# Four lower weight halves move from GpSimd to VectorE in the first step of a fused attention and MLP kernel

**Profile.** One profiled execution on the slowest core, in us unless ns is written; L12 is line 12 of the kernel. 1 busy time (PEld: TensorE's weight loads), 2 busy tenths in 40 slices (PEclk: granted clock), 3 DMA queues, 4 the chain that ended last, 5 costly groups with the idle time before them and its releaser, 6 DMA issues.

```text
span 947.9 us, 25383 instructions
## 1 busy us (share of the span) xinstructions
PE 912.9 (96%) x10960; PEld 836.3 (88%) x10960; DVE 686.9 (72%) x1211; ACT 524.2 (55%) x976; POOL 38.1 (4%) x66
## 2 busy tenths in 40 slices
PE   3589999999999999999999999999999999999997
PEld 3489999999999999999999998888888888888886
DVE  8878686686685765866855789876776867767765
ACT  4557746647646557456466766544544445445443
POOL 1251000000000000000000000000000000000000
PEclk8689999999999999999999999999999999999999
DMA  6453221221403212212004330010100100200000
GB/s 173 113 156 93 59 53 27 58 53 27 101 10 72 63 27 58 53 26 58 28 3 131 117 115 27 29 39 1 34 34 1 45 23 1 67 1 1 34 1 34
DMA packets 18682, 48.49 MB, mean 51 GB/s; under 512 B 2992, under 2 KB 6960, under 8 KB 18576
## 3 DMA queue, kind: packets, MB, share of 16 engines
q1 hardware_dynamic: 16480, 41.63, 16.1%
q0 software_dynamic: 1616, 4.89, 1.8%
q10 hardware_dynamic: 480, 0.40, 0.2%
HBM read 36.29 MB, written 9.44 MB: 48 GB/s over the span
## 4 chain that ended last, share of the span: by engine, by line
PE 87%; DVE 4%; ACT 3%; DMA 3%; issue 2%; POOL 0%; DVEq 0%; ACTq 0%; POOLq 0%; SPq 0%
PE psum L1620 21%; PE psum L1627 20%; PE psum L1538 19%; PE psum L1551 18%; PE psum L1311 3%; DMA x_raw<-x_y 2%; PE psum L1272 1%; PE psum L1388 1%; DVE faded L938 1%; PE psum L1353 1%; DVE state L941 1%; ACT arena L517 1%; ACT arena L519 1%; PE psum L1346 1%; DMA arena<-r_channels_dram 1%
## 5 line engine op out<-in xcount | busy, mean ns | idle before, releaser
L1538 PE MATMUL psum<-x_all,w_split 128*128 128x384 f32 x1152 | 226.6, 340 | 5.6 <-DVE x_all L953 3.9
L1551 PE MATMUL psum<-g_all,w_split 128*128 128x384 f32 x1152 | 224.5, 338 | 0.0
L1538 PEld LDWEIGHTS psum<-x_all,w_split 128*128 128x128 f32 x1152 | 201.0, 189 | 9.5 <-issue 7.5
L1551 PEld LDWEIGHTS psum<-g_all,w_split 128*128 128x128 f32 x1152 | 199.8, 188 | 2.4
L626 ACT ACTIVATE g_all<-eg 128x384 fp32r<-128x384 f32 x128 | 67.2, 525 | 110.3 <-DVE eg L1083 110.1
L1083 DVE SCALAR_TENSOR_TENSOR eg<-eg,psum 128x384 f32<-128x384 f32 x128 | 71.1, 555 | 77.1 <-ACT eg L596 77.0
L1005 DVE TENSOR_TENSOR gate<-expo,psum 128x512 f32<-128x512 f32 x96 | 65.8, 685 | 74.8 <-ACT expo L606 74.7
L606 ACT ACTIVATE expo<-psum 128x512 f32<-128x512 f32 x96 | 57.3, 597 | 101.2 <-PE psum L1620 100.4
L1620 PE MATMUL psum<-x_even,w_split 128*128 128x512 f32 x432 | 104.8, 395 | 0.0
L1088 DVE TENSOR_TENSOR g_all<-eg,g_all 128x384 fp32r<-128x384 f32 x128 | 72.0, 563 | 43.2 <-ACT g_all L626 42.6
L1620 PE MATMUL psum<-x_all,w_split 128*128 128x512 f32 x384 | 99.1, 390 | 0.0
(11 more groups left out here) (140 smaller groups left out, 1184.5 us busy)
## 6 DMA issues: line engine op xcount, KB each, us to landing
v_sb<-v_tokens_dram SPq DMA_DIRECT2D x8, 576.0 KB, 4.5
x_scratch<-x_y SPq DMA_DIRECT2D x8, 576.0 KB, 4.2
x<-x_scratch SPq DMA_DIRECT2D x6, 768.0 KB, 5.3
arena<-w_channels_dram SPq DMA_DIRECT2D x14, 288.0 KB, 5.5
arena<-k_channels_dram SPq DMA_DIRECT2D x14, 288.0 KB, 4.6
arena<-r_channels_dram SPq DMA_DIRECT2D x14, 288.0 KB, 4.7
x_y<-weights_dram SPq DMA_DIRECT2D x8, 384.0 KB, 3.5
w_place<-weights_dram SPq DMA_DIRECT2D x8, 384.0 KB, 3.5
```

Source lines behind the costliest of these rows:

```text
L1538: mm = pe.matmul(hidden(f), w_tile(f, lo, m * P), xx, start=n == 0, stop=n == 3 * KT - 1)
L1551: mm = pe.matmul(acc(to, m), w_tile(f, lo, (KT + m) * P), gg, start=f == 0 and n == 0, stop=f == NF - 1 and n == 2)
```

**Old kernel.**

| | us |
|---|---|
| median of three runs | 948.71 (948.1 to 949.83) |
| the profiled execution | 950.05 |
| its span in the profile | 947.9 |
| TensorE busy | 912.9 (96%) |
| VectorE busy | 686.9 (72%) |
| ScalarE busy | 524.2 (55%) |
| GpSimd busy | 38.1 (4%) |
| TensorE, share of the chain that ended last | 87% |

**Computes.**

```python
for t in range(S):
    cur = einsum('bhd,bhe->bhde', u * k[t], v[t])
    y[t] = einsum('bhd,bhde->bhe', r[t], state + cur)
    state = w[t] * state + einsum('bhd,bhe->bhde', k[t], v[t])
h = x @ w_in
g = where(h > 0, h, exp(min(h, 0)) - 1)
x = g @ w_out                       # MLP1
h = x @ w_in2
out = (h / (1 + exp(-1.702 * h))) @ w_out2
```

**Change tried.** VectorE makes lower halves 5 to 8 within step 1; GpSimd keeps 0 and 1 and still issues the loads. Where GpSimd made a half in four pieces of 192 columns, VectorE makes it in one operation of 768.

```diff
--- before.py
+++ after.py
@@ -36,7 +36,7 @@
 KK, WW, KT_AT = 0, 5, 6
 R_AT, Q_AT = (2, 4), (1, 3)
 
-POOL_FIRST, DVE_FIRST, POOL_LAST = 2, 5, 9
+POOL_FIRST, DVE_FIRST = 2, 5
 
 
 N_UK, N_LEV, N_UPD, N_PICK, N_TREE = 10, 12, 12, 6, 6
@@ -487,15 +487,12 @@
                 pool.wait_ge(xlo_first, KT)
                 pool.wait_ge(wlo_done, DVE_FIRST)
                 load(6)
-                w1_low(DVE_FIRST)
                 pool.wait_ge(wlo_done, DVE_FIRST + 1)
                 load(7)
                 pool.wait_ge(lev_done, lev(1, 0, 1))
                 load(8)
                 load(9)
                 for f in range(DVE_FIRST + 1, NF - TURNS):
-                    if f < POOL_LAST:
-                        w1_low(f)
                     pool.wait_ge(wlo_done, f + 1)
                     load(f + TURNS)
                 with pool.Fori(1, STEPS) as i:
@@ -1103,7 +1100,7 @@
 
                 def w1_low(f):
                     dve.wait_ge(whi_done, f + 1)
-                    if f in (POOL_FIRST, POOL_LAST):
+                    if f == POOL_FIRST:
                         dve.wait_ge(wlo_done, f)
                     at = 2 * f * WF
                     dve.tensor_tensor(w_split[:, at + WF:at + 2 * WF], w1_raw[f],
@@ -1116,6 +1113,7 @@
                             for f in fs:
                                 w1_low(f)
 
+                    lower(5)
                     for f in range(2, 2 + s):
                         whole(g, f)
                     gated(g, 2 + s)
@@ -1129,13 +1127,15 @@
                     grow_k(i, 3)
                     gate_lo(g, 4 + s)
                     pick(i, 4)
+                    lower(6)
                     gated(g, 5 + s)
                     grow_r(i, 4)
                     gate_lo(g, 5 + s)
                     grow_k(i, 4)
                     pick(i, 8)
+                    lower(7)
                     whole(g, 6 + s)
-                    lower(9)
+                    lower(8, 9)
                     grow_r(i, 5)
                     gated(g, 7 + s)
                     grow_k(i, 5)
```

**After the run.** About level: a run takes 0.27% more time than it did.

| | before | changed |
|---|---|---|
| median of 22 runs each, us | 949.28 (947.59 to 951.36) | 951.9 (949.04 to 954.25) |
| span of the profiled execution, us | 947.9 | 950.0 |
| VectorE busy, us | 686.9 | 689.0 |
| GpSimd busy, us | 38.1 | 24.9 |

The changed kernel is slower: the ratio is 1.0027, with a 95% interval of 1.0019 to 1.0036. Of some 949 us that is 2.6 us, between 1.8 and 3.4.

The account below looks back on a forecast made before the run. The prediction took TensorE as nearly always busy in step 1 and full later, so lost time stays lost. The later update's +3.2 us less 0.6 gave 2.6 us: 951.3 us, 8 times in 10 between 948.8 and 953.2.

Parts of the forecast that it names:

- The early gain: Step 1, before level 2: without GpSimd's 2 to 4 us operations, level 2 starts about 0.6 us earlier.
- The lower half 5 fits into idle time of VectorE: Step 1, VectorE: lower half 5 fits into an idle 1.1 us before the third gate.
- Lower half 6 ends at 73.8 us: Step 1, VectorE behind level 2's pick: 73.8 us instead of GpSimd's 64.5, delaying load 10, whose piece reaches ScalarE about 77.5.
- load 11 behind lower half 7: Step 1: its piece comes at about 82.5 us and holds the ELU of tile 7 to 83.3, against 80.5.
- The update of k for level 5: Step 1, VectorE: ends at 85.7 to 86.1 us, against 82.98; level 5 loses about 2.4 us net of the early gain.
- The sum: Whole kernel: 3.2 us for the later update, less 0.6 at level 2, gives 2.6 us slower.
- VectorE's four operations: Step 1: VectorE gains four operations of 0.95 us; lower halves 8 and 9 both stand before the fifth update of r.
- The other side: Step 1: loads land early enough, VectorE's idle places take the four halves, only 0.6 us at level 2 remains: 948.1 us.

**Why the prediction was right.**

The main cause of the slower time is that the raw weight pieces 7, 10 and 11 are loaded later (issued at 60.96, 73.17 and 77.97 us, before at 55.46, 64.83 and 68.25). The change moved the lower halves that free their places to a later point in VectorE's order, and ScalarE, which must make the high half of such a piece before the next ELU, waits 2.4 to 2.7 us for each. With the changed order kept and the three pieces in places of their own, loaded at about the times of before, the kernel took 948.49 us; the changed kernel on the same chip took 950.64 and the kernel before 948.57. Holding the loads back in the kernel before, with nothing added on VectorE, gave 952.24 us against 948.62.

- *The early gain: without GpSimd's subtractions beside it, VectorE's update for level 2 is about 0.6 us earlier.* Right. The wait before level 2 went from 1.26 to 0.74 us, 0.52 less (0.43 us was left of it in another profile of the changed kernel). The update of r took 1.75 us instead of 1.97 and the gate's subtraction behind it 0.55 instead of 0.95. The Trainium skill, SBUF — State Buffer, section "Who interferes with whom", says that a VectorE instruction with two SBUF inputs contends with a GpSimd instruction that reads SBUF; the trace agrees, with those two durations.
- *The lower half 5 fits into idle time of VectorE.* Right: it took 0.95 us from 59.71, and the gate behind it still waited 0.24 us for ScalarE.
- *Lower half 6 ends at 73.8 us, load 10 behind it reaches ScalarE at about 77.5 us, load 11 behind lower half 7 at 82.5.* Right, within 0.3 us. The profile of the changed kernel shows 72.88, 76.59 and 81.89 us, but its step 1 began 0.82 us earlier than that of the kernel before (level 1 at 57.90 instead of 58.72), from whose times the prediction was made; moved by 0.82 us they are 73.70, 77.41 and 82.71. Load 11 itself took 3.90 us, longer than the 3.4 us that the prediction took from a row of other loads.
- *The update of k for level 5 ends at 85.7 to 86.1 us, so level 5 loses about 2.4 us net.* Right. The end was 85.13, or 85.95 when moved by the same 0.82 us: counted from level 1 it came 2.97 us later than before. Level 5 took up 0.41 us of that, since it had begun 0.51 us after the update's end before and began 0.10 after it now. From level 1 to level 5 the kernel takes 2.56 us more.
- *The sum: 3.2 us for the later update, less 0.6 for the early gain, is 2.6.* The total was met, by luck in its two terms. The prediction's own times make the update 2.7 to 3.1 us later (85.7 to 86.1 against 82.98), not 3.2, and 2.97 was measured. And the early gain is not what comes off: it was spent before level 3. What came off was the slack of 0.41 us before level 5, which the prediction called hardly any.
- *VectorE's four operations are part of the price.* This was the weak term. They are not free: with the loads early, level 5 still waits 0.72 us, for VectorE, and from level 1 to the end that kernel is 0.6 us behind the kernel before in its profile (889.8 against 889.2 us, the changed kernel 892.1). But the time was 0.9994 of before (0.998 to 1.0009), so such a rest is not shown by the times. Four such operations added to the kernel before, where GpSimd's work stays, took 951.29 us against 948.62; so VectorE's work on top of GpSimd's costs, and an exchange of one for the other costs little or nothing, as far as these runs can tell.
- *What the sum left out:* load 7, which waits for lower half 5. It came 5.5 us later than before (60.96 instead of 55.46 us); ScalarE waited 2.54 us for it, and level 3 then 0.70, more than the 0.52 gained before level 2. Another 0.48 us were lost behind step 1, where the first units wait 0.80 us for the new tokens instead of 0.32; the kernel with early loads waits 0.80 us there too, so this is not from the loads.
- *The other side, that the loads land in time and only the gain at level 2 remains, 948.1 us:* that is nearly what the kernel with own places and spread loads does, 948.49 us; its condition failed with the shared places.

Open is a pause of TensorE within level 2 in the two kernels that have places of their own for all three pieces (1.47 us with loads 6 to 11 issued close together, 0.43 with them spread), at the same matmul in both and where the program has no wait. With the loads close together the kernel took 950.88 us against 948.62 (ratio 1.0014, 0.9998 to 1.0029), although no piece kept ScalarE waiting over 0.2 us. Whether it comes from the loads was not tried apart.

**What to carry to other kernels.**

Before moving a small operation to another engine, list what its completion releases. Here the cost was not the engine time of the moved subtractions but the transfers that waited for their buffers. In this kernel the move cost no time that the runs can show once the buffers it frees no longer gated a load that an in-order engine needs next; a place of its own for each gated load did it, with the loads spread out.

**What the runs showed of the hardware that was not expected.**

A wait of about 2.2 us on TensorE cost more in one execution than in another. In one profile of the changed kernel the wait before level 5 was 2.19 us and the granted clock stayed at 1.00; nine matmuls behind it took 1.84 us (the row of the stretch has its length, then busy time of TensorE, its weight loads, VectorE, ScalarE and GpSimd with instructions, granted clock, DMA share, GB/s):

```profile
86.04 1.84 PE L1551 MATMUL psum<-g_all,w_split 128*128 128x384 f32 x9
...
86.00:88.00 2.00, 2.00 (x19) 1.97 (x12) 2.00 (x4) 1.89 (x5) 0.54 (x1) 1.00 0.04 8
```

In another profile of the same kernel the wait was 2.15 us, the granted clock was then 0.57 and 0.58 in the next two stretches of 2 us, so that most of that time went by at the lower of the clock's two levels (1.2 GHz, against 2.4), and the same nine matmuls took 3.25 us, 1.41 us more. With the loads held back in the kernel before, a wait of 2.45 us had the same sequel, with a stretch at 0.50 and nine matmuls in 3.25 us. The Trainium skill, TensorE: Matmul & The Clock Gate, section "What's actually happening", says that TensorE is throttled by default and that activity releases the throttle; the traces agree in that the clock fell right behind a long wait, and they add that one wait of this length may be followed by the fall or not. How often it falls, and so what share of the slower median is its doing, is open; the profile with the clock at 1.00 is 2.9 us behind the kernel before without it, from level 1 to the end.

Three operations of VectorE before level 2 (the update of r, the gate's subtraction, the update of k) that took 3.25 us in sum in the changed kernel took 4.20 us beside GpSimd's subtraction in the kernel before with four more operations on VectorE, with the update of k at 1.34 us instead of 0.95.
